# Low-half row matmuls moved one high-half matmul later in the last stage of a three-stage mixture-of-experts kernel

## What was changed

In a chunk, low(s) now comes behind high(s + 1) in place of high(s). The low matmul of the fourth group comes at the beginning of the next chunk's rows, behind the next hidden matmul; in the last chunk of a block it closes that chunk. The signals to the other engines stay on the same low matmuls.

```diff
             def rows(b, par, fc, n, first):
                 i = (n * NBLK + b) * FC + fc
                 pe.wait_ge(lo_sb, i + 1)
-                for s in range(B):
+
+                def high(s):
                     if first and fc == 0:
                         pe.wait_ge(gs_lo, NG * n + s + 1)
                     if fc == 0 and s < B - 1:
...
                         wait_for(pe, yhi_sb, n * NBLK + b)
                     nc.tensor.matmul(p_y[s][:, 0:2 * D], h_hi[:, fc % 4, s * P:(s + 1) * P], w2s[:, fc, :],
                                      start=(fc == 0), stop=False)
+
+                def low(fc, s):
                     mm = nc.tensor.matmul(p_y[s][:, D:2 * D], h_lo[:, fc % 4, s * P:(s + 1) * P], w2s[:, fc, 0:D],
                                           start=False, stop=(fc == FC - 1))
                     if fc == FC - 1 or s == B - 1:
                         mm.then_inc(rows_ps, 1)
+
+                if fc > 0:
+                    low(fc - 1, B - 1)
+                high(0)
+                for s in range(1, B):
+                    high(s)
+                    low(fc, s - 1)
+                if fc == FC - 1:
+                    low(fc, B - 1)
```

## What the kernel has to compute

```python
def reference(**kwargs):
    ...
    attn_out = _attn_ref(**attn_kwargs)          # 4 x 3584 x 192
    x = attn_out.reshape(B * S, D)               # 14336 tokens, D = 192
    x = _moe_ref(x=x, **moe_kwargs)              # 8 experts x 4 slots, F = 1024
    return _moe2_ref(x=x, **moe2_kwargs)

def _moe2_ref(x, w_gate, w_output_gate, w1, w2):
    logits = x @ w_gate
    e_idx = np.argmax(logits, axis=1)
    ...                                          # softmax probability and sigmoid gate
    for e in range(E):
        mask = e_idx == e
        if not mask.any():
            continue
        h = np.maximum(x[mask] @ w1[e], 0.0)
        ye = h @ w2[e]
        out[mask] = gate_w[mask, None] * eom[mask, e, None] * ye
    return out.astype(np.float32)
```

## The kernel as it stood

| what | value |
|---|---|
| time, median of 3 runs | 556.86 us (556.19 to 557.8) |
| the profiled execution's own time | 556.78 us |
| its span | 555.0 us |
| PE, busy in the span | 532.7 us (96%) |
| DVE / ACT / POOL, busy | 441.3 / 290.1 / 168.6 us |
| PE from 300 to 540 us, busy | 240.00 of 240 us, granted clock 1.00 |
| high row matmuls (L911) | 896, 353 ns mean |
| low row matmuls (L913) | 896, 250 ns mean |
| hidden matmuls (L898) | 224, 423 ns mean |
| share of L911, L913, L898 in the chain of waits | 30%, 14%, 10% |

### Profiler output for the unedited kernel

One profiled execution on the slowest core, in us unless ns is written; L12 is line 12 of the kernel. 1 busy time (PEld: TensorE's weight loads), 2 busy tenths in 40 slices (PEclk: granted clock), 3 DMA queues, 4 the chain that ended last, 5 costly groups with the idle time before them and its releaser, 6 DMA issues.

```text
span 555.0 us, 13116 instructions
## 1 busy us (share of the span) xinstructions
PE 532.7 (96%) x4236; PEld 493.7 (89%) x4236; DVE 441.3 (80%) x956; ACT 290.1 (52%) x670; POOL 168.6 (30%) x105
## 2 busy tenths in 40 slices
PE   2999999999999998999999999999999999999995
PEld 1889998899988467999999999999999999999994
DVE  6789999999998635677788777787777777777875
ACT  2144544445444644555566555666555665555652
POOL 5968788888881243000000000000000000000000
PEclk9999999999999999999999999999999999999998
DMA  7545566765410903000001000001000001000011
GB/s 251 174 174 174 174 205 237 218 203 172 141 76 4 338 4 113 30 30 30 28 28 57 28 28 28 28 28 57 28 28 28 28 38 47 28 28 28 28 57 33
DMA packets 21028, 48.05 MB, mean 87 GB/s; under 512 B 2188, under 2 KB 13708, under 8 KB 19336
## 3 DMA queue, kind: packets, MB, share of 16 engines
q1 hardware_dynamic: 20880, 47.42, 25.4%
q10 hardware_dynamic: 120, 0.28, 0.2%
HBM read 36.68 MB, written 11.01 MB: 86 GB/s over the span
## 4 chain that ended last, share of the span: by engine, by line
PE 92%; ACT 2%; DMA 2%; DVE 1%; issue 1%; ACTq 0%; POOL 0%; SPq 0%; DVEq 0%; POOLq 0%
PE bank L911 30%; PE bank L687 19%; PE bank L913 14%; PE bank L898 10%; PE bank L718 3%; PE bank L729 3%; PE bank L870 3%; PE bank L736 2%; PE bank L889 2%; ACT xcT L507 2%; PE bank L755 1%; PE bank L819 1%; PE bank L840 1%; DMA x_raw<-in_x 1%; DMA w1e<-in_moe_w 1%
## 5 line engine op out<-in xcount | busy, mean ns | idle before, releaser
L911 PE MATMUL bank<-w2s,h_hi 128*128 128x384 f32 x896 | 266.3, 353 | 0.0
L913 PE MATMUL bank<-w2s,h_lo 128*128 128x192 f32 x896 | 224.3, 250 | 0.0
L1278 DVE SCALAR_TENSOR_TENSOR h_lo<-bank,h_hi 128x512 fp32r<-128x512 f32 x224 | 154.9, 692 | 43.6 <-ACT h_hi L633 36.2
L633 ACT ACTIVATE h_hi<-bank 128x512 fp32r<-128x512 f32 x224 | 135.6, 605 | 97.3 <-PE bank L898 94.0
L913 PEld LDWEIGHTS bank<-w2s,h_lo 128*128 128x128 f32 x896 | 170.4, 190 | 9.3
L911 PEld LDWEIGHTS bank<-w2s,h_hi 128*128 128x128 f32 x896 | 169.0, 189 | 0.2
L1012 DVE TENSOR_TENSOR prod<-x_raw,bank 128x1536 f32<-128x1536 f32 x70 | 119.8, 1745 | 1.1 <-DMA x_raw<-in_x 1.0
L687 PE MATMUL bank<-ident,prod 128*128 128x128 f32 x1020 | 118.6, 273 | 0.0
L687 PEld LDWEIGHTS bank<-ident,prod 128*128 128x128 f32 x1020 | 112.0, 141 | 5.5 <-issue 4.5
L440 POOL COPY c_tok<-c_hl 128x512 f32 (+1 forms) x28 | 17.1, 616 | 273.2 <-PE bank L870 266.0
L898 PE MATMUL bank<-cT,gs 128*128 128x512 f32 x224 | 94.5, 423 | 0.1
(11 more groups left out here) (131 smaller groups left out, 446.0 us busy)
## 6 DMA issues: line engine op xcount, KB each, us to landing
x_raw<-in_x SPq DMA_DIRECT2D x13, 1344.0 KB, 5.7
out<-y_all SPq DMA_DIRECT2D x27, 384.0 KB, 2.3
sw<-in_moe_w SPq DMA_DIRECT2D x8, 768.0 KB, 8.6
w_raw<-in_weight_gen SPq DMA_DIRECT2D x14, 224.0 KB, 7.9
sw2b<-in_moe_w SPq DMA_DIRECT2D x1, 3072.0 KB, 16.1
sw2a<-in_moe_w SPq DMA_DIRECT2D x2, 768.0 KB, 7.5
sw2b<-in_moe_w SPq DMA_DIRECT2D x1, 1536.0 KB, 8.2
x_raw<-in_x SPq DMA_DIRECT2D x1, 768.0 KB, 5.3
```

What stands on the lines that cost most here:

```text
L633: nc.scalar.activation(h_hi[:, fc % 4, :], p_h[fc % 2][:, :], ACT.Relu).then_inc(hi_sb, 1)
L911: nc.tensor.matmul(p_y[s][:, 0:2 * D], h_hi[:, fc % 4, s * P:(s + 1) * P], w2s[:, fc, :], start=(fc == 0), stop=False)
L913: mm = nc.tensor.matmul(p_y[s][:, D:2 * D], h_lo[:, fc % 4, s * P:(s + 1) * P], w2s[:, fc, 0:D], start=False, stop=(fc == FC - 1))
L1278: nc.vector.scalar_tensor_tensor(h_lo[:, fc % 4, :], p_h[fc % 2][:, :], 0.0, h_hi[:, fc % 4, :].bitcast(F32), ALU.max, ALU.subtract).then_ ...
```

## Expected

The prediction took TensorE to bound the last stage, busy 240.00 of 240 us between 300 and 540 us. With the pair staying at 0.28 us, the sum was about zero: 556.9 us, range 553.0 to 559.3.

## On the chip

The kernel needs nearly the same time, 0.35% more.

The changed kernel takes 558.14 us (median of 7 runs, 557.6 to 559.49) beside 556.44 us (also 7 runs) for the kernel before. The ratio is 1.0035, with a 95% interval of 1.002 to 1.005: about 1.7 us slower.

What follows compares the result with a forecast made beforehand.

Steps and rivals of the forecast that it cites:

- The bank just written costs nothing: Last stage, high-low pairs: what came before a pair sets its step, not the bank; first pair takes 0.18 us, another 0.20.
- no gain in the steady state: Last stage, successive matmuls: as many short lows and weight loads as before, pair stays at 0.28 us, sum about zero.
- A low is too short to cover one weight load: Last stage, high-low pairs: 0.11 us between loads hidden by only 192 columns; lows stay short, pair stays at 0.28 us.
- the slack at the block's end: Block's end: last evacuation ends at 408.68, matmul needing it starts at 409.04, slack 0.36 us; evacuations about 0.28 us later.
- The rival that came true: Block's end: later evacuations open a wait of 0.1 us in each of 27 blocks, 559.6 us; slower given 0.17.

## Looking back

### Why the time came out 1.7 us longer

The main cause: in nearly every block the fourth high matmul of the first chunk now waits for ScalarE's last read of its bank, the read that clears the fourth token group's result of the block before. The wait is 0.05 us a block. By the distances between the gate matmuls, the four of 16 columns that open each block, a block took 11.793 us before; with the change 24 of 26 take 11.85 us, and the two in which nothing waited take 11.803 us. That makes 24 x 0.047 = 1.1 us of the measured 1.7.

Three runs show that it is this wait. With the old order put back in the last chunk of each block alone, the read came earlier, the wait was gone, and the kernel took 557.34 us beside 557.23 us for the kernel before (ratio 1.0011, 0.9992 to 1.003). With the old order put back in the first chunk alone, the fourth high came later, the wait was gone too, and the kernel took 557.54 us (ratio 1.0008, 0.9993 to 1.0022). Against the changed kernel, the sum of the 26 block periods shrank by 1.0 and 1.2 us. With the lows of the last chunk pushed back by one more high, the wait grew to 0.22 us in each of 25 blocks and the kernel took 563.6 us. About 0.6 us of the 1.7 stays unassigned: 0.26 us in the block periods, 0.01 us in each, and the rest outside of them.

- *The bank just written costs nothing.* The prediction said so from one pair of the old trace, in which the low started 0.18 us behind its high, on the same bank, where others took 0.20. That was right: a chunk takes 1.367 us in both orders, and the 0.20 us stayed when the low added to another bank. Its forecast of no gain in the steady state stood on this.
- *A low is too short to cover one weight load.* The distance from load to load bears this out. The old lows with 240 in place of 192 columns made a pair only 3 ns longer, where 48 columns at the high's rate would be 21 ns. Across a low, 0.11 us pass from load to load in either order. Four gate matmuls of 16 columns have their loads just as far apart, since four loads span 0.52 us and one lasts 0.19 (kernel before):

```profile
407.01 0.52 PEld L889 LDWEIGHTS bank<-gst,cT 128*128 128x128 f32 x4
407.09 0.53 PE L889 MATMUL bank<-gst,cT 128*128 128x16 f32 x4
```

So the 0.11 us don't hang on the columns, and moving a low past a high shortened nothing. The Trainium skill, TensorE: Matmul & The Clock Gate, section "LDWEIGHTS (loading the stationary operand)", gives a load as its columns divided by 1.2, in ns; for 128 columns that makes 107 ns, an estimate. The 0.11 us from load to load across a low agrees with it, while a load's own record lasts 0.19 us and overlaps the next one. Whether the load itself sets the 0.11 us, or another fixed cost of a matmul with its own load, no run here separates.

- *The step that failed is the slack at the block's end.* The prediction set a delay of "about 0.28 us" against a slack of 0.36 us between the end of the last read and the start of the matmul that needs it, let the delay fit, and kept the wait as a mere rival. Three things were off. The delay was smaller: a low moved past one high, not past a pair of 0.28 us, and counted from the gate matmuls the last read ends 0.17 us later (408.68 - 407.09 = 1.59 us before, 410.60 - 408.84 = 1.76 us after). The slack was smaller too: what waits is the high's weight load, which started at 408.95 and not at 409.04 (kernel before), so it was 0.27 us:

```profile
408.95 0.19 PEld L911 LDWEIGHTS bank<-w2s,h_hi 128*128 128x128 f32 x1
```

And the change moved that load forward, which the prediction left out: in the first chunk two lows stand ahead of the fourth high in place of three. The load came 1.86 us after the gate matmuls before, and would have come 1.75 us (410.59) after them now. 0.27 - 0.17 - 0.11 leaves nothing, and a load that waits starts 0.05 us after the read's end: a wait of 0.05 us. The wrong step was to move only one end of the slack.

- *The size.* The rival that came true was priced at 0.1 us in each of 27 blocks, 2.7 us; it measured half of that per block, 1.1 us in all. The forecast of 556.9 us missed 558.14 us by 1.2 us, inside its range, but it forecast no change, and 0.35% more came, clear of the noise. That the range held is in part luck: the two shifts overran the slack by very little, and with the last chunk's lows one high later still, the kernel took 563.6 us.

### What to carry to other kernels

Before changing the order of matmuls on TensorE, look at the distance from weight load to weight load. Here it was 0.11 us across a matmul of 16, 192 or 240 columns, and moving such short matmuls about gained nothing. When work is delayed inside a pipelined block, work out both ends of every slack at the block's turn: how much later the producer ends, and how much earlier the consumer now asks. Here two shifts of 0.17 and 0.11 us ate a slack of 0.27 us. Either alone left it open: with the first shift alone the read ended 0.10 us ahead of the load, with the second alone 0.16 us, and in both the wait was gone.

### What the runs showed of the hardware

A wait for a bank can hold the weight load and not only the matmul: the fourth high's load stood still until about 0.05 us after ScalarE's read (410.60 to 410.64 with the change, and 412.27 to 412.32 with the last chunk's lows two highs late). So the slack is to be read at the load.

The step from a high to its low, 0.20 us with 192-column lows in the kernel before, became 0.17 to 0.19 us with 240-column lows, while the step from low to high grew from 0.08 to 0.11 us. The starts of the loads stayed 0.17 and 0.11 us apart in both kernels, so they are the steadier ruler.

Loads and matmuls of the whole array overlap: in the run with wider lows the next low's load starts 0.01 us after a high of 384 columns, and that low itself 0.16 to 0.18 us after its load, and both loads of a pair start inside its 0.28 us.
